# Two chained MLPs after a channel attention: a 384-byte buffer ahead of the second MLP's weights

## The diff under test

One allocation is added behind `stats` and ahead of the scope that holds `qk`. Nothing reads or writes it.

```
         tau_sb, rtau = stats[:, 0:1], stats[:, 1:2]
         neg_max, row_sum = stats[:, 2:4], stats[:, 4:6]
+
+        home = sb("home", [P, 96])
 
         QS, SQ = 4, 2
         with ExitStack() as early:
```

## What the kernel has to compute

```
qn = q / (norm(q, axis=1) + 1e-6);  kn = k / (norm(k, axis=1) + 1e-6)     # q, k, v: [2, 6080, 256]
a  = softmax(kn^T @ qn / tau)                                             # [2, 256, 256], over channels
x  = (v @ a).reshape(12160, 256)
x  = relu(x @ w_in1)^2 @ w_out1                                           # 256 -> 2048 -> 256
y  = relu(x @ w_in2)^2 @ w_out2                                           # 256 -> 2048 -> 256
```

## The kernel as it stood

| buffers | bytes | offset of the first from `w1h` |
|---|---|---|
| `w1h` `w1l` `o1h` `o1l` | 4 x 16384 | 0 |
| `xh` `xl` `yh` `yl` | 4 x 4096 | 65536 |
| `ystage` `xT` `out_sb` `v_sb` | 4 x 4096 | 81920 |
| `r_sb` `g_sb` | 2 x 4096 | 98304 |
| `gh` `gl` | 2 x 8192 | 106496 |
| `raw` `rawh` `rawl` `sumsq` | 4 x 4096 | 122880 |
| `s_acc` `ident` `ones` | 2048 + 512 + 512 | 139264 |
| `stats` | 128 | 142336 |
| `qk0`..`qk3`, `qk_squares0`, `qk_squares1`, `w_early` | 6 x 8192 + 16384 | 142464 |
| `w2h` `w2l` `o2h` `o2l`, in the place of the row above | 4 x 16384 | 142464 |

### Its profile

How to read it: one execution, slowest core, us unless ns; L and a number is a source line. 1 busy time by engine, 2 the same in 40 slices (tenths; PEclk the granted TensorE clock), 3 DMA queues, 4 the chain that set the end, 5 groups by cost and what they waited for, 6 DMA issues and landing times.

```text
span 2222.6 us, 29614 instructions
## 1 busy us (share of the span) xinstructions
PE 2207.3 (99%) x9836; PEld 1830.6 (82%) x9836; DVE 1253.1 (56%) x1875; ACT 1018.1 (46%) x1722; POOL 3.2 (0%) x10
## 2 busy tenths in 40 slices
PE   8999999999999999999999999999999999999998
PEld 7888888888888888888888888888888888888887
DVE  6765555555555555556655555555555555555544
ACT  5554444444444444444544444444444444444443
POOL 0000000000000000000000000000000000000000
PEclk9999999999999999999999999999999999999999
DMA  8310001100011000112111010110110101101001
GB/s 291 95 48 20 19 19 26 31 19 19 19 28 28 19 19 21 31 23 48 36 20 18 1 20 0 19 19 0 19 19 0 19 0 19 19 0 18 10 1 18
DMA packets 215873, 60.94 MB, mean 27 GB/s; under 512 B 199280, under 2 KB 203376, under 8 KB 215824
## 3 DMA queue, kind: packets, MB, share of 16 engines
q1 hardware_dynamic: 215824, 60.31, 11.6%
HBM read 47.84 MB, written 12.45 MB: 27 GB/s over the span
## 4 chain that ended last, share of the span: by engine, by line
PE 99%; DMA 0%; SPq 0%; ACT 0%; DVE 0%; issue 0%; DVEq 0%
PE bank L321 32%; PE bank L323 32%; PE bank L322 32%; PE bank L455 1%; DMA w_early<-in_moe_w_in 0%; SPq L231 0%; ACT w1h L521 0%; DMA qk<-in_k 0%; PE bank L402 0%; SPq L259 0%; ACT s_acc L592 0%; SPq L212 0%; DVE rawl L713 0%; DVE out_sb L726 0%; DVEq L90 0%
## 5 line engine op out<-in xcount | busy, mean ns | idle before, releaser
L747 DVE TENSOR_TENSOR g_sb<-r_sb 128x512 f32<-128x512 f32 (+1 forms) x768 | 527.5, 687 | 922.4 <-ACT r_sb L545 916.4
L545 ACT ACTIVATE r_sb<-bank 128x512 f32<-128x512 f32 (+1 forms) x768 | 456.5, 594 | 1134.9 <-PE bank L323 1130.0
L713 DVE TENSOR_TENSOR gl<-g_sb,gh 128x512 fp32r<-128x512 f32 (+1 forms) x768 | 520.0, 680 | 0.5 <-DVE g_sb L747 0.5
L533 ACT ACTIVATE gh<-r_sb 128x512 fp32r<-128x512 f32 (+1 forms) x768 | 470.9, 620 | 0.0
L321 PE MATMUL bank<-yh,w2h 128*128 128x512 f32 (+1 forms) x768 | 302.1, 393 | 0.0
L321 PE MATMUL bank<-gh,o2h 128*128 128x512 f32 (+1 forms) x768 | 301.6, 393 | 0.0
L323 PE MATMUL bank<-gh,o2l 128*128 128x512 f32 (+1 forms) x768 | 301.6, 393 | 0.0
L322 PE MATMUL bank<-yl,w2h 128*128 128x512 f32 (+1 forms) x768 | 301.0, 392 | 0.0
L322 PE MATMUL bank<-gl,o2h 128*128 128x512 f32 (+1 forms) x768 | 300.9, 392 | 0.0
L323 PE MATMUL bank<-yh,w2l 128*128 128x512 f32 (+1 forms) x768 | 300.8, 392 | 0.0
L321 PE MATMUL bank<-xh,w1h 128*128 128x512 f32 (+1 forms) x768 | 297.8, 388 | 0.0
(11 more groups left out here) (101 smaller groups left out, 1625.6 us busy)
## 6 DMA issues: line engine op xcount, KB each, us to landing
v_sb<-in_v SPq DMA_DIRECT2D x88, 128.0 KB, 3.0
out<-out_sb SPq DMA_DIRECT2D x88, 128.0 KB, 2.5
raw<-in_q SPq DMA_DIRECT2D x22, 256.0 KB, 2.7
raw<-in_k SPq DMA_DIRECT2D x22, 256.0 KB, 3.0
qk<-in_q SPq DMA_DIRECT2D x10, 512.0 KB, 4.3
qk<-in_k SPq DMA_DIRECT2D x10, 512.0 KB, 5.2
w_early<-in_moe_w_in SPq DMA_DIRECT2D x4, 512.0 KB, 6.5
xT<-in_moe_w_out SPq DMA_DIRECT2D x4, 512.0 KB, 3.8
```

The costliest lines, as they stand in the source:

```text
L533: nc.scalar.activation(gh[:, f % SLOTS, 0:n], r_sb[:, f % 2, 0:n], ACT.Square).then_inc(gh_done, 1)
L545: nc.scalar.activation(r_sb[:, f % 2, 0:n], h_ps[f % SLOTS][:, 0:n], ACT.Relu)\
L713: return nc.vector.tensor_tensor(dst, x, as32(hi), ALU.subtract)
L747: nc.vector.tensor_tensor(g_sb[:, f % 2, 0:n], r, r, ALU.mult).then_inc(sq_done, 1)
```

## A guess before measuring

TensorE's matmul pace was taken to bound the kernel; 26.5 us for the second MLP's weights plus 0.5 for the tails, 27.0 off the median of 2223.84, gave 2196.8 us, range 2192.5 to 2203.

## Measured

The kernel now needs 1.2% less time.

The changed kernel takes 2197.62 us (median of 4 runs, 2196.39 to 2198.68) against 2223.77 us for the kernel before (4 runs): ratio 0.9882, 95% interval 0.9868 to 0.9896. That is 26.2 us less, where 27.0 were forecast. The profiled execution took 2198.2 us with a span of 2196.1.

A forecast was written before the change was run, and what follows sets the result against it.

The forecast's parts named there:

- What bounds it: Whole kernel: PE is busy 2207.3 of 2222.6 us, so only matmul pace or the program's start can change the time.
- The second MLP's weights, 26.5 us: Stage B, 512 columns: takes stage A's pace of 226.7 ns, 1.20 us off each of 22 stage pairs.
- The reason given: Stage B is slower because its weights start 128 bytes past a multiple of 512 from w1h; the stationary operand's place counts.
- The tails, 0.5 us: 448-column tail stages: B goes from 204.0 to 202.7 ns a matmul, 0.5 us off.
- The cover: Stage B: VectorE and ScalarE still fit into a 12-matmul step shrunk from 2.79 to 2.72 us; nothing charged.
- The start, 0 us: Attention matmuls and early loads with qk moved: taken as 0, bounds 1.1 us either way and 0 to 2.3.
- The rule of the Trainium skill that was weighed here: Early loads: a descriptor not starting on 256 bytes is cut there, 132 beats for 128, some 1.3 us more.
- The region: Stage B: distance of its weights above all else costs the 5.7 ns, so no change, 2223.8 us; chance 0.09.
- the contents: Stage B: operand contents cause the slower pace, giving the same unchanged time, 2223.8 us; no change had 0.09.
- Only a part: Stage B: remainder and region each have a share; with half of the 27.0 gained, 2210.3 us; chance 0.05.
- Slower by the loads: First 51 us: misaligned early loads at half rate make PE wait, up to 46 us more, 2242.8 us; chance 0.02.

The follow-up runs named there:

- moving_off: Changed kernel with the 384 bytes between o1l and xh instead, so the moving operands start 384 bytes later and both weight sets stay put: 2245.19 us.
- all_shifted: Changed kernel with everything 384 bytes further, each buffer at a true multiple of 512 and offsets to each other kept: 2197.67 us.
- down_only: Changed kernel with the 384 bytes between w2l and o2h instead, so only the second MLP's down weights match the moving operand: 2213.99 us.
- rem384: Changed kernel with home of 256 bytes instead of 384, second MLP's weights at 384 modulo 512 against the moving buffers: 2223.53 us.
- rem256: Changed kernel with home of 128 bytes instead of 384, second MLP's weights at 256 modulo 512 against the moving buffers: 2197.16 us.
- rem192: Changed kernel with home of 576 bytes instead of 384, w2 at 192 modulo 256 against the moving buffers: 2206.27 us.
- tail_shift: Changed kernel with the moving operands of the 448-column tail stages placed 64 bytes into their buffers, no weight buffer moved: 2195.44 us.

## Looking back

### Why the prediction was right

*What bounds it.* Right. The pace of TensorE was all that changed, and all of it came through: nothing else became late.

*The second MLP's weights, 26.5 us.* Right in mechanism and size. A batch 1 pair fell by 1.22 us (1.20 forecast). In the first batch a pair fell a little less. From the timeline after the change, one pair:

```profile
299.17 0.39 PE L323 MATMUL bank<-xh,w1h 128*128 128x512 f32 x1
...
389.13 0.39 PE L323 MATMUL bank<-xh,w1h 128*128 128x512 f32 x1
```

89.96 us; the same pair before ran from 301.64 to 392.78, 91.14 us, which makes 1.18. The span fell by 26.5 us (2222.6 to 2196.1), half a microsecond under the 27.0, and the medians by 26.2: what lies around the span was 2.1 us in the profiled run after. Runs of one kernel scatter over 2 us, so the remainder is not worth a cause.

*The reason given.* Half right. "What is left is where the stationary operand lies" was right, and the argument that steps of 512 do not matter was sound, but the sum placed the weights a multiple of 512 from `w1h`. moving_off shows that they must agree with what is streamed; the layout before made the two the same thing. That a place counted from `w1h` gave the right time is owed to this layout. The prediction said only that a remainder modulo 512 can matter; the runs show that 256 is enough, which no row of the kernel before could tell, since its only two remainders were 0 and 128.

*The tails, 0.5 us.* Right: 202.7 ns for 204.0.

*The cover.* Right. In a B stretch after the change (PE, PEld, DVE, ACT, POOL busy, PEclk, DMA share, GB/s) VectorE and ScalarE have as much to do as in the earlier trace rows in 0.9 us less, and PE is never idle:

```profile
1245.50:1280.60 35.10, 35.10 (x157) 29.06 (x155) 19.52 (x31) 15.90 (x28) 0.00 (x0) 1.00 0.00 1
```

*The start, 0 us.* Right, within the scatter. The first stage A matmul starts at 70.19 us after and at 70.32 before. Over all traces, the four with `qk` at a multiple of 256 (before, all_shifted, down_only, rem384) have it at 70.16 to 70.32, the ten with another start of `qk` at 68.71 to 70.33. Loads into `qk` did land later, 6.6 us against 5.2:

```profile
qk<-in_k SPq DMA_DIRECT2D x10, 512.0 KB, 6.6
w_early<-in_moe_w_in SPq DMA_DIRECT2D x4, 512.0 KB, 6.5
```

But in all_shifted, where `qk` starts at a multiple of 256 again, they land in 6.3 us:

```profile
qk<-in_k SPq DMA_DIRECT2D x10, 512.0 KB, 6.3
w_early<-in_moe_w_in SPq DMA_DIRECT2D x4, 512.0 KB, 6.2
```

down_only, aligned as well, has 6.4, and rem256, misaligned, 5.7. So the later landing is not shown to come from the remainder, and it did not reach the path. The rule of the Trainium skill that was weighed here (page "DMA: Bandwidth & Descriptors", section "How a descriptor splits into AXI transactions") would have added 1.3 us by the estimate in the prediction. No trace bears it out: the start did not get longer in any of the ten. The scatter of the landings is too wide to say more.

*The rivals.* The region fell: `w2h` still lies above everything and runs at A's pace, and so did the contents, which are the same. The Trainium skill's rule that TensorE's two read ports are independent and that TensorE waits for no one (page "SBUF — State Buffer", section "Who interferes with whom") gave this rival its time. Its conclusion, that no placement matters, does not hold for the pace seen here: moving the operands by 128 bytes modulo 256 against each other costs 5.8 ns on top of 226.6 for each matmul. "Only a part" fell, B has the full pace. "Slower by the loads" fell. One figure of that rival was off: 31 us more on 46 is 1.7 times as long and not 1.6, which changes nothing.

### What to carry to other kernels

Where the profile shows two streams of matmuls alike in shape, operands' types and clock but with different start-to-start times, compare the addresses of their stationary and moving operands. Here 512-column matmuls ran fastest with the two a multiple of 256 bytes apart in the partition, which a single odd-sized buffer (the 128 bytes of `stats`) breaks for all that is allocated behind it; put small buffers last or pad them. Keep matched and mismatched matmuls apart if some must be mismatched, since alternating six and six cost more than the mean of the two, and read the pace from start times over a long stretch: single records overlap. At another number of columns measure again: at 448 a distance of 192 was faster than 0.

### What the runs showed of the hardware

- Weight loads of 512 bytes a partition beside 512 streamed float32r columns at the full 2.4 GHz clock: 226.6 ns per matmul at a distance of 0 or 256 modulo 512, 232.4 to 232.5 at 128 and 384, 233.3 to 233.4 at 32, 64, 160 and 224, 228.9 at 192. In the tails of B, at 448 columns, the order is another: 202.7 ns at 0, 204.0 at 128, 200.0 at 192, 206.7 at 224.
- The distance of the two operands counts and not their absolute place: 226.6 ns both in the changed kernel and in all_shifted, 200.0 ns at 448 columns both with the weights moved (rem192) and with the moving operand moved (tail_shift).
- The cost is there while ScalarE and VectorE are idle: 232.0 ns against 227.2 in the kernel before.
- The distance does not fix the pace alone: A's second tail, at a distance of 0, takes 202.6 ns a matmul in the changed kernel and 206.6 in rem192.
- Six matched and six mismatched in turn (down_only) run at 230.6 ns and keep only 9.7 of 26.2 us.
- Whether 226.6 ns still holds some of the same disturbance was not tried: all runs load a new weight tile beside every matmul. Nor was a remainder finer than 32 bytes.
